# Attention scores of the first stage kept in attention's own PSUM bank, with the eight pairs one after another

### Which function is being tuned?

```python
k_p = k.reshape(B, H, Sp, pool, D).mean(axis=3)       # 576 keys -> 72, pool = 8
v_p = v.reshape(B, H, Sp, pool, D).mean(axis=3)
scores = scale * np.matmul(q, k_p.transpose(0, 1, 3, 2))
scores = scores - np.max(scores, axis=-1, keepdims=True)
attn = np.exp(scores)
attn = attn / (np.sum(attn, axis=-1, keepdims=True) + 1e-09)
attn_out = np.matmul(attn, v_p)                       # 4608 tokens x 512
h = x @ w_in;  g = s * np.maximum(h, 0) ** 2 + b;  x = g @ w_out      # 512 -> 2048 -> 512
h = x @ w_in2; g = h / (1 + np.exp(-h));           out = g @ w_out2
```

### What was edited?

Before, the scores of four of the eight pairs (t = 5, 6, 9 and 10) went to a bank of the up products, and could be written while the pair before still had its transpositions or its values in `t_ps`. Now all eight pairs write their scores to `t_ps`, so each waits until the values of the pair before have been copied out (`x_summed`). The up products no longer wait for the borrowed bank. The table of steps is another: each pair's scores stand in or after the step of the values of the pair before.

```diff
 FIRST_TURNS = (
-    (2, 2, 3, 4, 5, 7, 11, 16),
-    (11, 11, 11, 11, 14, 17, 19, 21),
-    (19, 19, 20, 21, 22, 24, 25, 27),
-    (28, 28, 30, 30, 30, 34, 36, 37),
-    (64, 66, 67, 68, 69, 71, 72, 76),
-    (73, 73, 75, 77, 78, 80, 83, 87),
-    (83, 84, 85, 86, 87, 91, 92, 93),
-    (94, 94, 95, 96, 96, 98, 99, 100),
+    (2, 2, 2, 3, 4, 6, 7, 10),
+    (12, 12, 13, 13, 13, 18, 19, 20),
+    (20, 20, 21, 22, 23, 26, 27, 30),
+    (31, 31, 31, 32, 32, 36, 36, 37),
+    (62, 62, 64, 65, 66, 69, 70, 72),
+    (73, 73, 74, 75, 75, 78, 79, 81),
+    (82, 82, 83, 84, 85, 86, 88, 89),
+    (89, 89, 90, 91, 92, 95, 98, 101),
 )
...
-def lent(t):
-
-    if not PAIRS <= t < FIRST_PAIRS:
-        return None
-    q, i = divmod(UNIT_TURNS[0][t - PAIRS][0], PLAIN)
-    if i % 2 == 0 or q % 8 > 3 or (q % 8, i) == (0, 1) or (q % 8 == 3 and i > 3):
-        return None
-    return q // 8 * 16 + 4 * (q % 8) + i // 2 + 2
...
         def bank_of_turn(t, turn):
             if t >= PAIRS:
-                return up_banks[lent(t) % 3] if turn in ("scores", "sub") and lent(t) else t_ps
+                return t_ps
...
-                    if lent(t):
-                        pe.wait_ge(f_act1, lent(t) - 2)
-                    elif t > PAIRS:
+                    if t > PAIRS:
                         pe.wait_ge(x_summed, x_done(t - 1))
...
                 if not end:
-                    for t in range(PAIRS, FIRST_PAIRS):
-                        if lent(t) == n:
-                            pe.wait_ge(shifted, t + 1)
                     if n - layer * 16 >= 3:
```

### Where does the old version spend its time?

How to read it: one execution, slowest core, us unless ns; L and a number is a source line. 1 busy time by engine, 2 the same in 40 slices (tenths; PEclk the granted TensorE clock), 3 DMA queues, 4 the chain that set the end, 5 groups by cost and what they waited for, 6 DMA issues and landing times.

```text
span 1587.7 us, 19921 instructions
## 1 busy us (share of the span) xinstructions
PE 1567.9 (99%) x7890; PEld 1336.2 (84%) x7890; DVE 1009.2 (64%) x948; ACT 851.2 (54%) x884; POOL 241.4 (15%) x267
## 2 busy tenths in 40 slices
PE   8999999999999999999999999999999999999999
PEld 7999999888888888888888888888888888888887
DVE  6887879447865687468855883376547823673364
ACT  4674675566445643764455545753545447534442
POOL 4330321012311131113212220012010000000000
PEclk9999999999999999999999999999999999999999
DMA  6889998765666676655656676656565775555554
GB/s 191 318 335 372 379 340 313 286 227 208 199 204 206 210 261 239 204 202 199 215 198 213 202 263 242 209 192 202 196 202 176 253 245 191 192 193 192 193 190 167
DMA packets 106843, 365.96 MB, mean 231 GB/s; under 512 B 11264, under 2 KB 17408, under 8 KB 104704
## 3 DMA queue, kind: packets, MB, share of 16 engines
q1 hardware_dynamic: 101440, 355.51, 64.3%
q10 hardware_dynamic: 5312, 9.18, 1.6%
HBM read 288.23 MB, written 76.41 MB: 230 GB/s over the span
## 4 chain that ended last, share of the span: by engine, by line
PE 91%; DVE 3%; DMA 2%; POOL 1%; ACT 1%; issue 1%; SPq 0%; ACTq 0%; POOLq 0%
PE a_ps L974 22%; PE a_ps L952 21%; PE b_ps L952 16%; PE b_ps L974 15%; PE a_ps L881 4%; PE a_ps L903 2%; PE t_ps L814 2%; PE b_ps L881 2%; PE t_ps L837 2%; PE t_ps L848 2%; PE t_ps L856 1%; POOL v_stage L730 1%; PE t_ps L903 1%; DMA v_stage<-vP 1%; PE b_ps L903 1%
## 5 line engine op out<-in xcount | busy, mean ns | idle before, releaser
L1483 DVE TENSOR_TENSOR sp_lo<-gq,sp_hi 128x2016 fp32r<-128x2016 f32 (+1 forms) x104 | 188.0, 1821 | 142.1 <-ACT sp_hi L1166 141.9
L974 PE MATMUL a_ps<-sp_hi,ring 128*128 128x504 f32 x1024 | 274.5, 389 | 0.0
L952 PE MATMUL a_ps<-xc_hi,ring 128*128 128x504 f32 x1024 | 274.4, 389 | 0.0
L730 POOL TENSOR_TENSOR v_stage<-v_stage 72x512 f32<-72x512 f32 (+4 forms) x120 | 142.3, 1186 | 815.6 <-DMA v_stage<-vP 457.3
L974 PEld LDWEIGHTS a_ps<-sp_hi,ring 128*128 128x128 f32 x1024 | 192.3, 188 | 40.2
L952 PEld LDWEIGHTS a_ps<-xc_hi,ring 128*128 128x128 f32 x1024 | 192.3, 188 | 39.4
L1166 ACT ACTIVATE sp_hi<-gq 128x2016 fp32r<-128x2016 f32 (+1 forms) x104 | 153.9, 1495 | 105.8 <-PE b_ps L974 57.5
L952 PE MATMUL b_ps<-xc_hi,ring 128*128 128x504 f32 x768 | 206.0, 390 | 0.0
L974 PE MATMUL b_ps<-sp_hi,ring 128*128 128x504 f32 x768 | 205.7, 389 | 0.0
L952 PE MATMUL a_ps<-xc_lo,ring 128*128 128x504 f32 x512 | 178.2, 393 | 0.0
L974 PE MATMUL a_ps<-sp_lo,ring 128*128 128x504 f32 x512 | 169.9, 394 | 0.0
(11 more groups left out here) (197 smaller groups left out, 2256.7 us busy)
## 6 DMA issues: line engine op xcount, KB each, us to landing
ring<-w_dram SPq DMA_DIRECT2D x448, 512.0 KB, 3.3
w_dram<-w_stage SPq DMA_DIRECT2D x32, 1024.0 KB, 6.4
w_dram<-ring SPq DMA_DIRECT2D x48, 512.0 KB, 6.0
w_raw<-weights SPq DMA_DIRECT2D x16, 1024.0 KB, 7.2
v_stage<-vP SPq DMA_DIRECT2D x30, 288.0 KB
q_sb<-qT SPq DMA_DIRECT2D x29, 288.0 KB, 4.3
out<-yb ACTq DMA_DIRECT2D x15, 504.0 KB, 5.4
gq<-xa_dram SPq DMA_DIRECT2D x3, 2016.0 KB, 10.0
```

The costliest lines, as they stand in the source:

```text
L730: nc.gpsimd.tensor_tensor(left, left, right, ALU.add).then_inc(partial, 1)
L952: last = nc.tensor.matmul(bank[:, half, 0:th], ring[:, place_of(n), at:at + P], xc_of((xc_hi, xc_lo, xc_hi)[way], th)[:, j, k, :], start=( ...
L974: last = nc.tensor.matmul(bank[:, m, 0:th], ring[:, place_of(n), at:at + P], split_of((sp_hi, sp_lo, sp_hi)[way], th, turn, 2 * c + half), ...
L1483: nc.vector.tensor_tensor(dst, src, hi, ALU.subtract).then_inc(dlo_ready, 1)
```

### How fast was the old version?

| what | value |
|---|---|
| time, median of 3 | 1587.66 us (1586.96 to 1591.85) |
| profiled execution: its own time, its span | 1589.46 us, 1587.7 us |
| TensorE busy (matmul) | 1567.9 us, 99% |
| VectorE, ScalarE, GpSimd busy | 64%, 54%, 15% |
| granted TensorE clock, mean | 0.998 |
| DMA | 230 GB/s over the span |

### What happened to the run time?

Change in run time: +0.4%.

| | before | after |
|---|---|---|
| time, median of 20 runs each | 1587.39 us | 1593.99 us |
| ratio, 95% interval | | 1.004 [1.0029, 1.0051] |
| profiled execution: its own time, its span | 1589.46, 1587.7 us | 1592.33, 1590.4 us |

A forecast was written before the change was run, and what follows sets the result against it. TensorE, busy 99% of the span, was taken to bound the kernel, so only gaps in its stream count. Waits of 2.4 and 0.9 us sum to +3.3 us, less 1 us: +2.3 us, 1590.0 us, range 1586.0 to 1595.0.

The forecast's parts named there:

- Handovers of the bank in one step: First stage, third and eighth pair: scores in the step of the previous pair's values; TensorE waits 0.8 us each.
- The prediction's rival: First stage: copies behind 1 us weight splits, handovers 2 to 3 us each; about +9 us, 1597 us; slower 0.25.
- Both transpositions of the fourth pair in one step: First stage, fourth pair: TensorE waits for another 0.65 us copy between its two transpositions, 0.8 us.
- Four products between scores and transposition are too few: First stage: waits of 0.9 us come at pairs one and seven, one goes at the eighth; +0.9 us.
- The credit of 1 us: Near the first stage's end: the 3.2 us weight-split wait absorbs part of the delay; 1 us taken off.
- the prediction's sum before its credit: First stage: handovers and fourth pair's wait, 2.4 us, plus 0.9 us for too few products; +3.3 us.

### Why the time came out so, and what the prediction had right and wrong

The main cause: the new table of steps makes TensorE, which bounds the kernel, wait. In the first stage, where the change lies, it idles for 9.07 us instead of 5.18 us, the stage takes 245.74 us instead of 241.13 us, and nothing later gives it back (1308.0 us behind the stage, 1307.1 us before). One bank for all pairs does not by itself cost the time: with all scores still in attention's own bank, but other steps with at least one product between two pairs, the kernel took 1590.62 us beside 1588.71 us of the kernel before, 1.0008 [0.9996, 1.0019]. With the lending put back under the new steps, where it reaches two pairs, the kernel took 1593.23 us beside 1586.87 us, still 1.0039. The bank has its part only where the table hands it from pair to pair within one step: two waits of 0.83 us, 1.66 of the 3.88 us that idle time grew by.

The prediction said 1590.0 us (1586.0 to 1595.0), +2.3 us, most likely within 0.3%; measured were 1593.99 us, +6.6 us, and +4.3 us in a second measurement (1592.98 beside 1588.71 us). The direction and the mechanism, waits in TensorE's own stream at the new steps, held; the size was too small. The 0.4% lies inside the range, but outside the band that the prediction held most likely; slower had been given 0.25. Point by point:

- Handovers of the bank in one step (a pair's scores wait for the copy of the values of the pair before), for the third and the eighth pair, at 0.8 us each: right. Both waited 0.83 us: ScalarE's copy of 0.65 us and what lies between the engines. With four more such handovers the kernel took 1597.7 us, 1.0073 of before, with 5.2 us of such waits. The prediction's rival, handovers of 2 to 3 us each because the copies stand behind weight splits, did not come. A table with other steps showed that it can: there a copy stood behind a split that waited for its load, and TensorE waited 3.89 us.
- Both transpositions of the fourth pair in one step, at 0.8 us: right, 0.91 us. That the third pair's second transposition would wait 0.47 us, although a product lies between, was not seen: ScalarE was busy with an activation, a square and a split of the products' results, which stand ahead of the copy in its order.
- Four products between scores and transposition are too few, 0.9 us at the first and the seventh pair, and six enough for the eighth: mis-sized. The first pair waited 0.42 us (0.17 us in the second measurement), the seventh with its four products not at all, the eighth with six still 0.26 us instead of 0.92 us. So the term came to 0.24 us given back instead of 0.9 us lost. The number of products alone does not set this wait: the seventh pair with the same four products waited 1.47 us in a run with other steps. VectorE's other work around the step counts too.
- The fifth pair, between the two layers, has no term in the prediction; it has seven products in both tables. It cost more than any other single wait: its wait went from 0.82 to 2.07 us. Its transposition was moved two steps forward, 3.2 us, while its normalisation, behind the weight splits in VectorE's order, came forward by only 1.9 us against TensorE's stream (it ended 131.4 us into the stage before and 132.9 us after, with TensorE 3.4 us later by step 62). VectorE's normalisation before, then after (start, us, instruction):

```profile
169.41 1.50 DVE L1361 TENSOR_TENSOR probs<-probs,rden 128x720 f32<-128x720 f32 x1
```

```profile
168.69 0.90 DVE L1346 TENSOR_TENSOR probs<-probs,rden 128x720 f32<-128x720 f32 x1
```

- The credit of 1 us, that the 3.2 us wait for the last weight split would take up a part of the delay: wrong, and the step that failed clearly. The wait was 3.28 us after, for the split ended 233.0 us into the stage before and 237.6 us after: it moved along with the delay. The chain of both traces leads back from the split through VectorE's work to products of TensorE, in the trace after to one that ended at 250.65 us, in the trace before also through a load of 8.83 us that VectorE's sums release. With four more handovers the wait shrank by only 0.4 us while the stage grew by 5.68 us.
- The restart after a wait was not counted: about 0.2 us each (0.74 instead of 0.55 us for five transpositions), 0.7 us in all.

That idle time grew by 3.88 us, beside the 3.3 us of the prediction's sum before its credit, is partly luck. The handovers and the fourth pair came out as priced, 2.57 us beside 2.4 us, but the distances gave back 0.24 us instead of costing 0.9 us, and waits without a term, the fifth pair's above all, added 1.55 us.

Put together, 3.88 us of idle time and 0.7 us of restarts make the 4.61 us of the stage. The remainder up to the measured 6.6 us (interval 4.6 to 8.1 us, from 0.29% and 0.51%) stays open. It may be chance in the granted clock. Among launches with the same mean granted clock, 0.999, the changed kernel took 4.45 us longer in the second measurement (means of 7 and of 8 launches, 1592.12 and 1587.67 us), which is the stage's difference; the clocks of the kernel before in the first measurement are not known, so this is not shown for the 6.6 us. Within the stage, too, the clock differs from execution to execution: in the stage of two other kernels, behind waits of 2.07 and 3.89 us, TensorE went on at half clock, 1.2 GHz instead of 2.4 GHz (granted clock 0.54 and 0.52), for a stretch that the changed kernel's own two profiles don't have there.

### What carries over to other kernels?

Where one engine is busy 99% of the time, a reordering is priced wait by wait in its own stream, one handover at a time; ask of every wait which engine's order the releasing instruction stands in, and what stands ahead of it there, above all something that waits for a load. Do not count on a later wait to take a delay up where its chain is released by the delayed engine itself: here it gave nothing back (3.2 us before, 3.28 us after). A shared buffer without overlap need not cost time if one independent product lies between its last use and the next, as in the table that took 1.0008 of before, and if the copy that frees it does not stand behind a load.

### What did the runs show of the hardware?

- The same wait does not always cost the same. Behind a 2.07 us wait four matmuls took 0.70 us in one execution (granted clock 1.00) and 1.16 us in another (0.54, half clock, 1.2 GHz), in kernels that differ only in other steps. After the wait for the split, 2.87 to 3.82 us long, the clock fell in all seven traces: in the kernel before it was 0.59 for the next 4.1 us and 1.00 behind, and 48 matmuls took 8.15 us there and 6.32 us elsewhere in the stage, so by estimate that wait costs 1.8 us more than its length. The Trainium skill, "TensorE: Matmul & The Clock Gate", section "HAM oscillation — how this bites in real kernels", tells of a matmul kernel in which waits for loads let the clock fall, so that the products behind them run cold. The traces agree behind the wait for the split; behind the 2.07 us wait one trace agrees and one does not.
- The start is not steady: the first product began between 36.42 and 40.16 us after the first instruction in code that all these kernels share. It goes with the granted clock: over the first 36 us this was 1.00 in the four traces that began the product between 36.42 and 36.93 us, and 0.91 to 0.95 in the three that began it between 39.47 and 40.16 us. Among what else varied is the small load of `b`, 3.65 us in the changed kernel's trace and 5.41 us in the trace before. Two spans alone can therefore mislead by 3 us.
